# Attention scores of six of eight units as three fp32r passes instead of one fp32 product

### What is the reference?

```python
# 1. attention, q/k/v (2, 8, 768, 64): a window of 16 keys to each side, and 24 block summaries
k_sum = k.reshape(B, H, 24, 32, 64).max(axis=3)
v_sum = v.reshape(B, H, 24, 32, 64).mean(axis=3)
scores = concat([where(|i - j| < 16, q @ k.T / 8, -1e9), q @ k_sum.T / 8 + log(32)])
a = exp(scores - max);  a /= sum(a) + 1e-9
x = a @ concat([v, v_sum])                     # seen as 1536 x 512
# 2. eight experts, each row to its argmax expert
logits = x @ w_gate + modality_bias[modality_id]
x[mask_e] = gate * (relu(x[mask_e] @ w1[e]) @ w2[e])
# 3. gated MLP
out = (silu(x @ w_gate2) * (x @ w_val)) @ w_out
```

### What does the change do?

In units 1 to 6 queries and keys are held as an fp32r high part and an fp32r low part (the value less its high part), and a step's scores are high x high + high x low + low x high. `kT_hi` and `qT_hi` lie where `kT` and `qT` lie; the low parts have memory of their own.

- VectorE, for the queries: writes the high part, then subtracts for the low part.
- ScalarE, for the keys: also copies all 768 transposed columns to `k_raw`, and takes the window copies in another order.
- GpSimd, for the keys: six subtractions a unit make the low parts.
- The zero rows of the high and low keys are filled at the start, by GpSimd and ScalarE.
- Products of zeros (bf16, 512 columns) run on TensorE before the first transpose (12) and in the first unit (4 and 6).

```diff
+SPLIT_UNITS = range(1, 7)
+RAW = 4
 # GpSimd
+            nc.gpsimd.memset(blank[:], 0.0).then_inc(blanked, 1)
+            pool.wait_ge(blanked, 1)
+            nc.gpsimd.memset(zeros[:], 0.0).then_inc(zero_filled, 1)
...
+            def split_keys(unit):
+                s, done = unit % 2, 6 * (unit - 1)
+
+                def low_of(rows, cols, hh, source, n):
+                    nc.gpsimd.tensor_tensor(kT_lo[s][rows, cols[0], hh, cols[1]], source, kT_hi[rows, s, cols[0], hh, cols[1]],
+                                            ALU.subtract).then_inc(k_low, 1)
+                    pool.wait_ge(k_low, done + n)
...
+                halves = [slice(hh * D, (hh + 1) * D) for hh in range(2)]
+                pool.wait_ge(k_raw_copied, unit)
+                for hh, rows in enumerate(halves):
+                    pool.wait_ge(k_copied, 4 * unit + hh + 1)
+                    low_of(rows, (slice(0, TQ, TQ - 1), slice(0, KEYS)), hh, raw_windows(rows, 0, SPAN, 2), hh + 1)
+                pool.wait_ge(k_ready, 2 * (unit + 1))
+                for hh, rows in enumerate(halves):
+                    low_of(rows, (slice(0, TQ), slice(KEYS, COLS)), hh, ksum[rows, :].unsqueeze(1).broadcast_to([D, TQ, NB]), hh + 3)
+                for hh, rows in enumerate(halves):
+                    pool.wait_ge(k_copied, 4 * unit + hh + 3)
+                    low_of(rows, (slice(1, TQ - 1), slice(0, KEYS)), hh, raw_windows(rows, KEY0[1], P, TQ - 2), hh + 5)
...
+            zero_high(1)
             sum_parts(0, 0)
             pool.wait_ge(v_zeroed, 10)
             spread_means(0, 0)
-            nc.gpsimd.memset(zeros[:], 0.0).then_inc(zero_filled, 1)
-            pool.wait_ge(zero_filled, 5)
             sum_parts(1, 1)
+            split_keys(1)
+            spread_means(1, 1)
+            pool.wait_ge(scores_done, TQ)
+            zero_high(0)
             sum_parts(2, 0)
-            spread_means(1, 1)
+            split_keys(2)
...
                     spread_means(unit, unit % 2)
+                    if unit + 1 in SPLIT_UNITS:
+                        split_keys(unit + 1)
+                    elif unit + 1 < E:
+                        zero_last()
 # TensorE
+            def blanks(count):
+                for _ in range(count):
+                    mm(ps[:, 7, :], blank[:, 0:P], blank[:, P:5 * P], start=True, stop=True)
...
-                    lhsT = qT[:, s, t * P:(t + 1) * P]
-                    mm(ps[:, 2 + n % 2, 0:2 * COLS], lhsT, kT[:, s, t].rearrange("p h c -> p (h c)"),
-                       start=True, stop=True).then_inc(scores_done, 1)
+                    if unit in SPLIT_UNITS:
+                        if t < 2:
+                            pe.wait_ge(k_low, 6 * (unit - 1) + (4, 6)[t])
+                            pe.wait_ge(q_low, 2 * unit)
+                        kh, kl = (a.rearrange("p h c -> p (h c)") for a in (kT_hi[:, s, t], kT_lo[s][:, t]))
+                        mm(o, qT_hi[:, s, tile], kh, start=True, stop=False)
+                        mm(o, qT_hi[:, s, tile], kl, start=False, stop=False)
+                        mm(o, qT_lo[:, s, tile], kh, start=False, stop=True).then_inc(scores_done, 1)
+                    else:
+                        mm(o, qT[:, s, tile], kT[:, s, t].rearrange("p h c -> p (h c)"),
+                           start=True, stop=True).then_inc(scores_done, 1)
...
                     if t == (0 if unit else 1):
+                        if unit == 0:
+                            blanks(4)
                         turn_q(unit + 1)
                     elif t == 2:
+                        if unit == 0:
+                            blanks(6)
                         turn_k(unit + 1)
...
+            pe.wait_ge(blanked, 1)
+            blanks(12)
             pe.wait_ge(ident_in, 16)
             turn_k(0)
 # ScalarE
+                if piece == RAW:
+                    nc.scalar.copy(k_raw[:], k_turns(unit)[:, 0:S]).then_inc(k_raw_copied, 1)
...
-                    for piece in {3: (0, 1), 4: (2,), 5: (3,)}.get(t, ()):
+                    pieces = {3: (RAW, 0), 4: (1, 2), 5: (3,)} if unit + 1 in SPLIT_UNITS else {3: (0, 1), 4: (2,), 5: (3,)}
+                    for piece in pieces.get(t, ()):
                         copy_k(unit + 1, (unit + 1) % 2, piece)
...
+            act.wait_ge(zero_filled, 1)
+            for s in (1, 0):
+                for hh in range(2):
+                    rows = slice((1 - hh) * D, (2 - hh) * D)
+                    nc.scalar.copy(kT_lo[s][rows, :, hh, :],
+                                   zeros[rows, 0:1].unsqueeze(2).broadcast_to([D, TQ, COLS])).then_inc(low_zeroed, 1)
 # VectorE
+                qT_of = qT_hi if unit in SPLIT_UNITS else qT
+                V.tensor_copy(qT_of[:, s, cols], turned[:, cols]).then_inc(q_copied, 1)
+                if unit in SPLIT_UNITS:
+                    dve.wait_ge(q_copied, 2 * unit + half + 1)
+                    V.tensor_tensor(qT_lo[:, s, cols], turned[:, cols], qT_hi[:, s, cols], ALU.subtract).then_inc(q_low, 1)
```

More of the change, by code:

```diff
@@ L200, in build @@
         kT, at = place("kT", at, [P, 2, TQ, 2, COLS], F32)
+        QT = at
         qT, at = place("qT", at, [P, 2, S], F32)
         assert at <= XIN, (at, XIN)
+        kT_hi, qT_hi = place("kT_hi", KT, [P, 2, TQ, 2, COLS], F32R)[0], place("qT_hi", QT, [P, 2, S], F32R)[0]
+        kT_lo0, low = place("kT_lo0", WX1 - WCH * CHUNK * 2, [P, TQ, 2, COLS], F32R)
+        qT_lo, low = place("qT_lo", low, [P, 2, S], F32R)
+        assert low <= WX1, (low, WX1)
+        k_raw, low = place("k_raw", XIN + DM * 4 * 3, [P, S], F32)
+        assert low <= XIN + DM * 4 * 5, low
+        kT_lo1, low = place("kT_lo1", XIN + DM * 4 * 5, [P, TQ, 2, COLS], F32R)
+        assert low <= XNAT, (low, XNAT)
+        kT_lo = (kT_lo0, kT_lo1)
         xin1, at1 = place("xin1", KT, [P, DM], F32)
@@ L217, in build @@
         att, at = place("att", at, [P, NATT], F32)
+        blank, at = place("blank", at, [P, 5 * P], BF16)
         assert base + at <= nc.sbuf_usable_end, (base + at, nc.sbuf_usable_end)
@@ L297, in build @@
         small_in = sem("small_in")
-        zero_filled = sem("zero_filled")
+        zero_filled, blanked = sem("zero_filled"), sem("blanked")
         pads_zeroed = sem("pads_zeroed")
@@ L301, in build @@
         q_copied, k_copied, blocks_maxed, k_ready = sem("q_copied"), sem("k_copied"), sem("blocks_maxed"), sem("k_ready")
+        k_raw_copied, k_low, q_low, low_zeroed, high_zeroed = sem("k_raw_copied"), sem("k_low"), sem("q_low"), sem("low_zeroed"), sem("high_zeroed")
+        last_zeroed = sem("last_zeroed")
         k_half, first_keys, near_keys, first_maxes = sem("k_half"), sem("first_keys"), sem("near_keys"), sem("first_maxes")
@@ L497, in _ @@
         def _(pool):
+            nc.gpsimd.memset(blank[:], 0.0).then_inc(blanked, 1)
+            pool.wait_ge(blanked, 1)
+            nc.gpsimd.memset(zeros[:], 0.0).then_inc(zero_filled, 1)
+            pool.wait_ge(zero_filled, 1)
             for hh in range(2):
-                nc.gpsimd.memset(kT[(1 - hh) * D:(2 - hh) * D, :, :, hh, :].rearrange("p s t c -> p (s t) c"), 0.0).then_inc(zero_filled, 1)
-                pool.wait_ge(zero_filled, hh + 1)
+                nc.gpsimd.memset(kT[(1 - hh) * D:(2 - hh) * D, 0, :, hh, :], 0.0).then_inc(zero_filled, 1)
+                pool.wait_ge(zero_filled, hh + 2)
@@ L502, in _, with zero_high @@
             nc.gpsimd.memset(pr[:, :, :, COLS:COLS + 1], EPS).then_inc(zero_filled, 1)
             nc.gpsimd.memset(pr[:, :, :, COLS + 1:PADC], 0.0).then_inc(zero_filled, 1)
-            pool.wait_ge(zero_filled, 4)
+            pool.wait_ge(zero_filled, 5)
+            def zero_high(s):
+                for hh in range(2):
+                    rows = slice((1 - hh) * D, (2 - hh) * D)
+                    nc.gpsimd.tensor_copy(kT_hi[rows, s, :, hh, :],
+                                          zeros[rows, 0:1].unsqueeze(2).broadcast_to([D, TQ, COLS])).then_inc(high_zeroed, 1)
+                    pool.wait_ge(high_zeroed, 2 * (1 - s) + hh + 1)
@@ new lines, in zero_last, with raw_windows @@
+            def zero_last():
+                pool.wait_ge(scores_done, TQ * SPLIT_UNITS[-1])
+                for hh in range(2):
+                    nc.gpsimd.memset(kT[(1 - hh) * D:(2 - hh) * D, 1, :, hh, :], 0.0).then_inc(last_zeroed, 1)
+                    pool.wait_ge(last_zeroed, hh + 1)
+            def split_keys(unit):
[4 more added lines that the diff above has]
+                    pool.wait_ge(k_low, done + n)
+                def raw_windows(rows, first, stride, count):
+                    whole = k_raw[rows, :]
+                    return bass.AP(whole.tensor, whole.offset + first, [list(whole.ap[0]), [stride, count], [1, KEYS]])
+                halves = [slice(hh * D, (hh + 1) * D) for hh in range(2)]
[9 more added lines that the diff above has]
+                    low_of(rows, (slice(1, TQ - 1), slice(0, KEYS)), hh, raw_windows(rows, KEY0[1], P, TQ - 2), hh + 5)
```

(42 more changed lines are left out.)

### What did one profiled run look like?

One profiled execution on the slowest core, in us unless ns is written; L12 is line 12 of the kernel. 1 busy time (PEld: TensorE's weight loads), 2 busy tenths in 40 slices (PEclk: granted clock), 3 DMA queues, 4 the chain that ended last, 5 costly groups with the idle time before them and its releaser, 6 DMA issues.

```text
span 582.9 us, 9627 instructions
## 1 busy us (share of the span) xinstructions
PE 564.9 (97%) x2921; PEld 467.8 (80%) x2922; DVE 325.8 (56%) x777; ACT 249.4 (43%) x465; POOL 194.2 (33%) x205
## 2 busy tenths in 40 slices
PE   5899999999999999999999999999999999999995
PEld 3688888788888888888778788888888888888784
DVE  5667678769256551122366478845848457493600
ACT  3677777951245541122345454433433233341500
POOL 4452237403440011000013133224847475463311
PEclk9999999999999999999999999999999999999999
DMA  8886668413569641111165413413112011100100
GB/s 185 176 225 163 166 150 298 148 54 145 147 106 299 226 144 55 36 53 38 51 205 181 145 54 109 126 37 108 38 36 67 20 60 36 38 1 0 73 36 36
DMA packets 80873, 62.22 MB, mean 107 GB/s; under 512 B 46768, under 2 KB 65600, under 8 KB 80832
## 3 DMA queue, kind: packets, MB, share of 16 engines
q1 hardware_dynamic: 71664, 44.62, 28.1%
q10 hardware_dynamic: 6176, 8.67, 4.9%
q0 software_dynamic: 2992, 8.42, 3.9%
HBM read 49.62 MB, written 12.07 MB: 106 GB/s over the span
## 4 chain that ended last, share of the span: by engine, by line
PE 88%; DMA 3%; DVE 3%; issue 2%; ACT 1%; SPq 1%; ACTq 0%; POOLq 0%; POOL 0%; DVEq 0%
PE ps L1051 7%; PE ps L1053 7%; PE ps L1052 7%; PE ps L990 5%; PE ps L992 5%; PE ps L991 5%; PE ps L845 4%; PE ps L887 4%; PE ps L889 4%; PE ps L847 4%; PE ps L888 4%; PE ps L846 4%; PE ps L754 4%; PE ps L982 3%; PE ps L980 3%; PE ps L981 3%
## 5 line engine op out<-in xcount | busy, mean ns | idle before, releaser
L1051 PE MATMUL ps<-xops,wops 128*128 128x512 f32 x168 | 65.6, 390 | 0.0
L1053 PE MATMUL ps<-xops,wops 128*128 128x512 f32 x168 | 65.5, 390 | 0.0
L1052 PE MATMUL ps<-xops,wops 128*128 128x512 f32 x168 | 65.5, 390 | 0.0
L613 POOL TENSOR_TENSOR x2in<-x2in,sorted__53 128x512 f32<-128x512 f32 x12 | 13.3, 1105 | 134.0 <-DMA x2in<-y_sorted 133.3
L887 PE MATMUL ps<-wx,hT 128*128 (+1 forms) x112 | 44.9, 401 | 0.5 <-DVE hT L1604 0.5
L845 PE MATMUL ps<-wx,xT 128*128 (+1 forms) x112 | 45.3, 405 | 0.0
L889 PE MATMUL ps<-wx,hT 128*128 (+1 forms) x112 | 44.0, 393 | 0.0
L847 PE MATMUL ps<-wx,xT 128*128 (+1 forms) x112 | 44.0, 392 | 0.0
L888 PE MATMUL ps<-wx,hT 128*128 (+1 forms) x112 | 43.9, 392 | 0.0
L846 PE MATMUL ps<-wx,xT 128*128 (+1 forms) x112 | 43.9, 392 | 0.0
L1185 ACT CAST hT<-ps 128x512 fp32r<-128x512 f32 x28 | 15.2, 590 | 64.5 <-PE ps L864 64.3
(11 more groups left out here) (279 smaller groups left out, 1404.3 us busy)
## 6 DMA issues: line engine op xcount, KB each, us to landing
raw<-in_moe_w_dram SPq DMA_DIRECT2D x24, 512.0 KB, 4.7
xin<-x_in_slots ACTq DMA_DIRECT2D x16, 256.0 KB, 2.7
y_sorted<-ysb ACTq DMA_DIRECT2D x14, 256.0 KB
vm<-in_v_dram SPq DMA_DIRECT2D x16, 192.0 KB, 3.8
raw<-in_moe_w_gate_dram SPq DMA_DIRECT2D x12, 256.0 KB, 3.1
raw<-in_moe_w_val_dram SPq DMA_DIRECT2D x12, 256.0 KB, 3.4
raw<-in_moe_w_out_dram SPq DMA_DIRECT2D x12, 256.0 KB, 3.9
x2in<-y_sorted SPq DMA_DIRECT2D x12, 256.0 KB, 3.5
```

Source lines behind the costliest of these rows:

```text
L1051: mm(o, wh, xh, start=(fresh and kk == 0), stop=False, skip_group_check=True)
L1052: mm(o, wh, xl, start=False, stop=False, skip_group_check=True)
L1053: last = mm(o, wl, xh, start=False, stop=(ends and kk == 1), skip_group_check=True)
```

### What were the times without the change?

| what | value |
|---|---|
| time, median of 3 runs | 588.5 us (584.97 to 590.57) |
| the profiled execution's own time | 584.73 us |
| its span | 582.9 us |
| TensorE (PE) busy | 564.9 us, 97% |
| VectorE (DVE) busy | 325.8 us, 56% |
| ScalarE (ACT) busy | 249.4 us, 43% |
| GpSimd (POOL) busy | 194.2 us, 33% |
| score products (L754), 96 records for 48 steps | 40.5 us busy |

### What was expected?

TensorE, never resting in the attention stage, was taken as the bound: 6.3 us freed if nothing waits, but low-key waits of about 1.7 us a unit, six units, cost 10 us, less 1 us. Forecast 597 us, range 588 to 606.

### Did it help?

New time over old: 1.0503, so slower.

The changed kernel took 617.41 us, median of six runs (612.91 to 619.60), against 587.62 us for the kernel before in the same runs: ratio 1.0503, 95% interval 1.0469 to 1.0538. It is slower by about 30 us. The profiled execution has a span of 615.5 us against 582.9.

The account below looks back on a forecast made before the run.

Parts of the forecast that it names:

- the new chain: Before each split unit's first score: ScalarE's raw and half copies, then GpSimd's subtractions; score at 62.0 against 60.81 us.
- 1.2 us a unit for the first score: Loss per split unit because its first score waits for the low keys: 62.0 us against 60.81.
- the 0.7 us that four cheaper scores were to bring: Four cheaper scores bring a split unit's first score 0.7 us earlier, from 62.7 to 62.0 us.
- GpSimd's later sums I take as about nil: GpSimd's sums after its low-key subtractions, taken with the first unit's zero products as costing about nil.
- The gain: On TensorE, three fp32r passes of 0.50 us replace a 0.67 us score: 0.17 us freed each, 6.3 us in all.
- The second score's wait of 0.5 us: Two 640-column GpSimd subtractions, 1.56 us each, hold each split unit's second tile some 0.5 us beyond its natural place.
- ScalarE's added work: ScalarE's raw copy of 768 columns, 0.8 us, put with one 0.43 us half copy ahead of the other half.
- The forecast of the other side, 582 us if GpSimd's work hides: If GpSimd's subtracts run much faster or hide behind earlier steps' queue, the 6.3 us gain remains: about 582 us.

### Why was the prediction right in direction and wrong in size?

The main cause of the 30 us is the work given to GpSimd: the low parts of the keys. With all of the change in place except these subtractions (a block of zeros in their stead, high x low left out of the scores) the kernel took 590.31 us, against 617.41 with them and 587.62 before the change. So 26 to 27 us are GpSimd's low keys with the waits that hang on them, and about 3 to 4 us belong to the rest.

- **That the new chain ends behind the first score was right.** The prediction followed ScalarE's raw copy, the two half copies of the edge tiles' keys and GpSimd's subtractions, and let the unit's first score wait for them. The trace shows that very order, ending in pauses of up to 2.65 us. ScalarE's new copies were priced well (0.79 and 0.42 us measured, 0.8 and 0.43 forecast). The sum was too small: the prediction had 1.2 us a unit for the first score. From the fourth score of unit 3 to the first of unit 4 it was 60.87 - 55.28 = 5.59 us before and 79.84 - 71.77 = 8.07 after, 2.5 us more. About 0.55 us of what is missing lies behind ScalarE's exponential. From its end to the first score the prediction had 62.7 - 60.43 = 2.27 us, and the trace 79.84 - 77.02 = 2.82: scaled from 2.4 ns a column of a 512-column subtraction, 320 and twice 144 columns were put at 1.48 us, but they took 0.86 + 1.04 = 1.90, with some tenths between one engine and the next. The other 0.8 us is, but for 0.1, the 0.7 us that four cheaper scores were to bring, and which did not come: from the fourth score to the end of that exponential it was 5.15 us before and is 5.25 now, with ScalarE working without a break ahead of it. GpSimd stands idle there, 5.16 us before unit 4's first subtraction, until ScalarE's copies come; what an earlier place for these copies would be worth, no run tested.
- **"GpSimd's later sums I take as about nil" is the step that failed outright.** GpSimd works through its queue in order, and the sums and the spreading of the block means stand behind the low keys. In the changed kernel TensorE waited for the means 3.23 us in unit 2, where the routing's preparation also moved back in the queue, and 1.71 us in unit 7. From its first score to the next unit's first, unit 2 took 21.46 us where units 3 and 4 took 16.64 and 16.47, and unit 7's six scores spread over 14.53 us against 9.99 before the change. By these distances some 9 of the 30 us are the means (an estimate, with the slow clock behind the two pauses in it). In units 3 to 6 the sums cost nothing as the kernel stands, but they are next in line: with the scores no longer waiting for the low keys, and everything else as changed, the kernel still took 609.67 us; now TensorE waited 10.7 us for block means, and a unit took 14.90 us against 12.72. Two loops run through GpSimd, and taking away the wait that shows leaves the other almost as long. In that run the order of the rows is plain, each copy of means starting only when the subtractions and sums ahead of it have ended. The Trainium skill's page "TensorE: Matmul & The Clock Gate" (under "Architectural detail: the array is 16× 32×32, not 1× 128×128", on engine queue depths) states that each of GpSimd's cores takes its work strictly first in, first out; these rows agree.
- **The clock was left out.** The prediction priced TensorE's waits and kept its speed. Behind the pause of 3.23 us the granted clock is 0.50 for 5.8 us. Between a unit's first and second score it is 0.59 to 0.74 on the mean behind five of the six pauses and 1.00 behind the shortest (1.12 us); the distance of these two scores, 2.80 us before the change, is 3.41 to 4.19 behind the five. With the pauses filled by products of zeros the kernel took 611.88 us, and the last score began 6.5 us earlier: some 6 of the 30 us are the clock. That the clock knows two rates, 1.2 and 2.4 GHz, and that activity releases the higher one, stands in the Trainium skill, page "TensorE: Matmul & The Clock Gate", part on the HAM clock gate; the granted clock of 0.50 (the lower rate) from 54.4 to 60.2 us behind a pause and of 1.00 (the higher) from 67.3 to 77.0 agrees.
- **The gain was mis-sized by half.** 0.17 us a score were forecast, from the 0.23 us pitch of 512-column passes. It is 0.08: the first of three passes takes 0.25 us and only the others 0.17. In the changed kernel even this gain is lost in the waits: with one fp32 product in place of the three passes, and the low keys still waited for, it took 616.11 us.
- **The second score's wait of 0.5 us was right as a term, and hidden.** It shows as 0.42 to 0.45 us a unit when the pauses are filled; in the changed kernel, where the slow clock brings TensorE late to the second score, it shows once, with 0.45 us, in the unit without a slow stretch.
- **ScalarE's added work was only counted in the chain of the keys.** It also holds back the probability copies: without low keys a unit still takes 13.38 us against 12.72. That loss is larger than what the cheaper scores bring back, so even free low keys would not have made the kernel faster in this arrangement.

The forecast of the other side, 582 us if GpSimd's work hides, was thus wrong as well: with that work gone altogether the time is 590.31 us.

How much of what is left without low keys (3.9 us against the kernel before in the same runs) is ScalarE's raw copy and how much VectorE's low queries was not taken apart by a run. The trace shows about 1 us ahead of the first split unit, and then in a unit about 0.2 us in front of the key transposes that wait for the low queries, and 0.4 us each at two steps where a probability copy comes late.

### What carries over to other kernels?

When work is moved to a lightly busy engine (GpSimd was at 33%), don't price its own operations alone: write down its queue for one period, with everything that stands behind the new work, and ask who waits for that. Here a loop from TensorE through ScalarE's copies and GpSimd back to TensorE set the period, 16.6 us a unit, though GpSimd itself stood idle in it for 5 us; with its most visible wait taken away a second loop of 14.9 us was left. And a pause of a microsecond or two on a saturated TensorE can cost more than its length, because the products behind it may run at half the clock.

### What was not expected of the hardware?

- Pauses of TensorE of 1.1 to 2.7 us, in a stretch otherwise full of work, were often followed by a granted clock of about half, but not each of them, and not by their length: with one product a score, the product behind a pause of 2.23 us took 0.86 us and the one behind a pause of 2.22 us took 1.56; behind a pause of 1.12 us the clock was 0.50 for 5.3 us.
- Three fp32r passes of 368 columns into the same accumulation do not take three times the pitch of a pass: 0.25, 0.17 and 0.17 us. Why the first takes longer, no run shows.
- GpSimd's subtraction on 64 partitions took 0.48 us for 144 columns, 0.86 for 320 and 1.56 for 640: 3.4, 2.7 and 2.4 ns a column. The short ones cost more a column; those of 144 also read the same 24 block maxima six times over, which no run took apart from their length.
